# Banded and pooled attention before two expert layers: sets of 58 queries against 64 keys, pooled maximum as bias of the exponential, gate logits with the gates as fixed operand

**Profiler page.** One profiled execution on the slowest core, in us unless ns is written; L12 is line 12 of the kernel. 1 busy time (PEld: TensorE's weight loads), 2 busy tenths in 40 slices (PEclk: granted clock), 3 DMA queues, 4 the chain that ended last, 5 costly groups with the idle time before them and its releaser, 6 DMA issues.

```text
span 770.8 us, 15525 instructions
## 1 busy us (share of the span) xinstructions
PE 722.6 (94%) x4867; PEld 594.3 (77%) x4868; DVE 494.9 (64%) x942; ACT 333.4 (43%) x430; POOL 196.0 (25%) x250
## 2 busy tenths in 40 slices
PE   4699999999999999999999889999999999999993
PEld 3577888878888788888778677688888888888882
DVE  8887997498588979798979668513335413636100
ACT  2344656516264444465526240224446424655221
POOL 3768856011112112121111001011212211222111
PEclk9997999899999999999999989899999999999997
DMA  9966423959244626264644304313535714551100
GB/s 252 277 178 183 135 99 128 332 187 392 79 141 158 228 91 239 81 219 155 252 151 150 136 28 137 124 45 104 205 118 171 249 41 150 182 207 42 53 28 17
DMA packets 46871, 118.35 MB, mean 154 GB/s; under 512 B 6231, under 2 KB 6231, under 8 KB 46128
## 3 DMA queue, kind: packets, MB, share of 16 engines
q1 hardware_dynamic: 35840, 88.40, 35.2%
q0 software_dynamic: 7200, 22.55, 8.5%
q10 hardware_dynamic: 3792, 6.87, 2.4%
HBM read 100.76 MB, written 18.09 MB: 154 GB/s over the span
## 4 chain that ended last, share of the span: by engine, by line
PE 62%; DVE 18%; issue 9%; POOL 3%; DMA 3%; DVEq 2%; ACT 2%; POOLq 0%; SPq 0%; ACTq 0%
PE psum L1161 16%; PE psum L1133 15%; PE psum L1139 8%; PE psum L1166 8%; PE psum L1148 4%; DVE w_lo L742 4%; DVE psum L900 3%; DMA staged<-in_v_rows 2%; PE psum L1119 2%; PE psum L1057 1%; DVE l_now L900 1%; PE psum L1181 1%; DVE hid_lo L889 1%; POOL v_sum L409 1%; PE psum L1064 1%
## 5 line engine op out<-in xcount | busy, mean ns | idle before, releaser
L742 DVE TENSOR_TENSOR w_lo<-staged,w_hi 128x1024 f32 (+1 forms) x128 | 148.1, 1220 | 25.8 <-issue 23.0
L1161 PE MATMUL psum<-w_hi,hid_hi 128*128 128x512 f32 x352 | 141.6, 402 | 4.5 <-ACT hid_hi L596 2.9
L889 DVE TENSOR_TENSOR hid_lo<-psum,hid_hi 128x1024 fp32r<-128x1024 f32 x44 | 53.7, 1221 | 141.1 <-ACT hid_hi L596 141.1
L1133 PE MATMUL psum<-w_hi,x_hi 128*128 128x512 f32 x352 | 142.8, 406 | 1.6 <-ACT x_hi L575 1.6
L1133 PE MATMUL psum<-w_lo,x_hi 128*128 128x512 f32 x352 | 140.1, 398 | 0.0
L1161 PE MATMUL psum<-w_lo,hid_hi 128*128 128x512 f32 x352 | 137.9, 392 | 0.0
L546 ACT ACTIVATE w_hi<-staged 128x1024 f32 (+1 forms) x128 | 125.2, 1048 | 5.6 <-issue 3.7
L569 ACT ACTIVATE y_sb<-psum,gate_list 128x512 f32<-128x512 f32 x44 | 30.3, 690 | 203.1 <-PE psum L1166 200.1
L900 DVE CUSTOM_DVE_ANT_0 psum<-y_sb,wg 128x512 f32<-128x512 f32 x168 | 109.9, 726 | 0.0
L1139 PE MATMUL psum<-w_hi,x_lo 128*128 128x512 f32 x352 | 90.0, 397 | 3.4 <-DVE x_lo L883 3.4
L589 ACT ACTIVATE hid<-psum 128x1024 f32<-128x1024 f32 x44 | 45.2, 1027 | 99.6 <-PE psum L1139 99.6
(11 more groups left out here) (173 smaller groups left out, 907.5 us busy)
## 6 DMA issues: line engine op xcount, KB each, us to landing
staged<-in_moe_w SPq DMA_DIRECT2D x128, 512.0 KB, 5.3
y_rows<-y_sb POOLq DMA_DIRECT2D x22, 256.0 KB, 4.5
v_win<-in_v_rows SPq DMA_DIRECT2D x36, 140.0 KB
kT<-in_k_cols SPq DMA_DIRECT2D x16, 296.0 KB, 9.5
qT<-in_q_cols SPq DMA_DIRECT2D x16, 288.0 KB, 10.8
staged<-in_v_rows SPq DMA_DIRECT2D x8, 576.0 KB
x_rows<-x_out ACTq DMA_DIRECT2D x18, 256.0 KB, 4.0
wg<-in_w_gate_t ACTq DMA_DIRECT2D x1, 2048.0 KB, 9.5
```

What stands on the lines that cost most here:

```text
L742: w.tensor_tensor(w_lo[:, at], staged[:, c * PIECE:(c + 1) * PIECE], w_hi[:, at].bitcast(F32), ALU.subtract).then_inc(lo_done[half], 1)
L889: w.tensor_tensor(lo, psum[:, 2:4, :], hi.bitcast(F32), ALU.subtract).then_inc(hT_lo, 1)
L1133: m.matmul(psum[:, c, :], x_hi[:, i, :], wt[:, o:o + 512], start=(i == 0 and wt is w_hi), stop=False)
L1161: m.matmul(psum[:, 5, :], hid_hi[:, i, :], wt[:, o:o + DM], start=(i == 0 and wt is w_hi), stop=False)
```

**Timings so far.**

| | before |
|---|---|
| median of 3 runs | 774.89 us |
| profiled execution | 772.51 us, its span 770.8 us |
| mean granted clock of TensorE | 0.968 |
| busy over the span: TensorE, VectorE, ScalarE, GpSimd | 94%, 64%, 43%, 25% |
| 0 to 30 us: TensorE, VectorE busy, DMA share | 12.44, 26.02 us, 0.91 |
| 30 to 60 us: TensorE, VectorE, GpSimd busy, DMA share | 28.06, 25.34, 20.58 us, 0.77 |
| 60 to 90 us: TensorE, VectorE busy, granted clock | 28.53, 25.09 us, 0.83 |
| 120 to 150 us: TensorE, VectorE, ScalarE busy | 28.79, 14.97, 17.15 us |

**Task.**

```python
# q, k, v: (4, 8, 576, 64) float32; factor = 4
q_d, k_d, v_d = means over groups of 4 positions             # 144 positions
out_up  = repeat(softmax(q_d @ k_d.T / 8) @ v_d, 4)          # pooled attention
scores  = where(|i - j| < 4, q @ k.T / 8, -1e9)              # band of 7 keys
out     = out_up + softmax(scores) @ v
x = out as (2304, 512)
for layer in 2:                                              # 8 experts, 512 -> 1024 -> 512, top 1
    e = argmax(x @ w_gate); gate = softmax(x @ w_gate)[e]    # layer 1 also: sigmoid(x @ w_output_gate)[e]
    x = gate * (relu(x @ w1[e]) @ w2[e])
```

**Change tried.**

- A local unit has 116 queries: two sets of 58 queries against 64 keys. Each batch has five such units (the last has 112), so there are 20 local units and 36 slots. Two heads lie side by side in 128 columns and are turned by one transposition, 4 for a unit and not 8; the copy out of PSUM is one bank of 128 x 512 and not 70 x 1024. The product with V has 64 rows in each matmul.
- In a pooled unit VectorE only takes the maximum and scales it; ScalarE takes the exponential straight from PSUM in four activations, with the maximum as bias and the row sum accumulated. The keys of two heads are turned in three parts of 80, 128 and 80 keys, and the product with V is three matmuls in place of four.
- Gate logits: the gates are the fixed operand, in four column tiles of 32, the tokens move; ScalarE copies the partial sums, and one more matmul adds them up.
- The sums of V lie in another layout, in seven steps a batch. The order of units and of the V steps is adapted.

```diff
-QS = 64
-KS = QS + 2 * BAND
-SUBS = P // QS
+KS = 64
+QS = KS - 2 * BAND
+SUBS = 2
+UNIT = SUBS * QS
+UNITS_A_BATCH = -(-S // UNIT)
+LOCALS = B * UNITS_A_BATCH
...
     def __init__(self):
-        names = ("p00 p01 p02 p03 l0 l1 p10 l2 p11 l3 p12 p13 l4 p20 l5 p21 l6 p22 l7 p23 l8 "
-                 "l9 p30 l10 p31 l11 p32 l12 p33 l13 l14 l15 l16 l17").split()
+        names = ("p00 p01 p02 p03 l0 l1 p10 l2 p11 l3 p12 l4 p13 l5 p20 l6 p21 l7 p22 l8 p23 l9 "
+                 "p30 l10 p31 l11 p32 l12 p33 l13 l14 l15 l16 l17 l18 l19").split()
         self.units = [("pooled", int(u[1]), int(u[2])) if u[0] == "p" else ("local", int(u[1:])) for u in names]
...
-        for b, slots in ((1, (6, 6, 7, 7, 8, 8)), (2, (10, 11, 12, 13, 14, 15)), (3, (18, 19, 20, 21, 22, 23))):
-            for i, slot in enumerate(slots):
-                self.v_steps[slot].append((b, i // (FACTOR - 1), i % (FACTOR - 1) + 1))
+        for b, slots in ((0, (3, 3, 3)), (1, (6, 6, 7, 7, 8, 8, 9)), (2, (12, 13, 14, 14, 15, 16, 17)),
+                         (3, (19, 20, 21, 22, 22, 23, 24))):
+            for step, slot in enumerate(slots):
+                self.v_steps[slot].append((b, step, step == len(slots) - 1))
         self.n_pooled = {k: sum(u[0] == "pooled" for u in self.units[:k]) for k in range(self.n + 1)}
+        self.tile_after = {}
+        for i in range(TOK_TILES):
+            unit = next(u for u in range(LOCALS) if sum(tokens(u)) >= (i + 1) * P)
+            self.tile_after[self.place(("local", unit))] = i
...
+        sum_rows = sb_early("sum_rows", [P, 2 * E])
+        part_logits = sb_early("part_logits", [P, P])
+        v_win = sb_early("v_win", [P, WINDOWS, SUBS, DM // 2])
+        raw_alone = staged[0:KEYS_ALONE, W1_SIZE:W1_SIZE + FACTOR * DM].rearrange("p (f d) -> p f d", f=FACTOR)
...
+        xT = qT
+        local_out = psum[:, ps_o:ps_o + 2, :].rearrange("p r (a n) -> p (r a) n", a=HP // 2)
...
+                    total = raw_both[:, 0, :].rearrange("p (a d) -> p a d", a=HP).unsqueeze(2).to_broadcast([P, HP, 2, D])
+                    g.tensor_tensor(v_sum_both[:, b % 2, :, :].rearrange("p a (s d) -> p a s d", s=2), total,
+                                    select[:, :].unsqueeze(1).unsqueeze(3).to_broadcast([P, HP, 2, D]),
+                                    ALU.mult).then_inc(v_pooled, 1)
 
             for k in order.slots:
                 if order.unit(k, "local"):
                     shift(k)
                 if order.unit(k - 1):
                     normalise(k - 1)
-                for step in order.v_steps[k]:
-                    sum_v(*step)
...
                 if order.unit(k, "local"):
-                    a.activation(probT[k % 2][:, :, :].rearrange("p (s a) n -> p s (a n)", s=2),
-                                 psum[0:KS, tr:tr + 2, :], ACT.Copy).then_inc(bank_read, 1)
+                    a.activation(turned[k % 2][:, :], psum[:, tr, :], ACT.Copy).then_inc(bank_read, 1)
                 else:
-                    a.activation(dprobT[k % 2][:, :, :, :].rearrange("p s c n -> p s (c n)"),
-                                 psum[0:HALF, tr:tr + 2, 0:2 * SD], ACT.Copy).then_inc(bank_read, 1)
+                    a.activation(turned[k % 2][:, 0:3 * SD], psum[:, tr, 0:3 * SD], ACT.Copy).then_inc(bank_read, 1)
 
             def pooled_out(k):
...
+            def parts_out(i):
+                act.wait_ge(l_mm, i + 1)
+                act.wait_ge(l_sum, i)
+                a.activation(part_logits[:, :], psum[:, logits_bank(i), 0:P], ACT.Copy).then_inc(l_part, 1)
+
             def logits_out(i):
-                act.wait_ge(l_mm, i + 1)
-                a.activation(logits[:, i, :], psum[:, logits_bank(i), 0:2 * E], ACT.Copy).then_inc(l_copy, 1)
+                act.wait_ge(l_sum, i + 1)
+                a.activation(logits[:, i, :], psum[:, logits_bank(i), P:P + 2 * E], ACT.Copy).then_inc(l_copy, 1)
 
             def exps(k):
                 act.wait_ge(s_read, k + 1)
                 if order.unit(k, "local"):
                     act.wait_ge(shifted_in, k + 1 - order.n_pooled[k])
-                    a.activation(prob[k % RING][:, :, 0:KS], prob[k % RING][:, :, 0:KS], ACT.Exp,
-                                 scale=SCALE).then_inc(s_exp, 1)
+                    a.activation(keys[k % RING], keys[k % RING], ACT.Exp, scale=SCALE).then_inc(s_exp, 1)
                 else:
-                    a.activation(dprob[k % RING][:, :, :, 0:SD], dprob[k % RING][:, :, :, 0:SD], ACT.Exp,
-                                 scale=SCALE / FACTOR ** 2).then_inc(s_exp, 1)
+                    if k >= RING:
+                        act.wait_ge(bank_full, k - RING + 1)
+                    for s in range(2):
+                        for c in range(2):
+                            ins = a.activation(dprob[k % RING][:, c, s * SD:(s + 1) * SD], pooled_scores(k)[:, s, c, :],
+                                               ACT.Exp, scale=SCALE / FACTOR ** 2, bias=dmax[:, k % RING, c, s:s + 1],
+                                               accum_out=dsum[:, k % RING, c, s:s + 1])
+                    ins.then_inc(s_exp, 1)
 
             for k in order.slots:
-                if order.unit(k - TURN - 3, "local"):
-                    logits_out(order.units[k - TURN - 3][1])
+                if k - TURN - 3 in order.tile_after:
+                    parts_out(order.tile_after[k - TURN - 3])
                 if order.unit(k - 1):
                     exps(k - 1)
                 if order.unit(k - TURN):
                     probs_out(k - TURN)
-                if order.unit(k - TURN - 2, "local"):
-                    rows_out(order.units[k - TURN - 2][1])
+                if k - TURN - 3 in order.tile_after:
+                    logits_out(order.tile_after[k - TURN - 3])
+                if k - TURN - 2 in order.tile_after:
+                    rows_out(order.tile_after[k - TURN - 2])
...
-                    chain.link(w.tensor_reduce(top, banks, X_AXIS, ALU.max))
-                    w.tensor_tensor(dprob[k % RING][:, :, :, 0:SD], banks,
-                                    top.unsqueeze(3).to_broadcast([HALF, 2, 2, SD]), ALU.subtract).then_inc(s_read, 1)
+                    chain.link(w.tensor_reduce(top, banks.rearrange("p s c n -> p c s n"), X_AXIS, ALU.max))
+                    w.tensor_scalar(top, top, -SCALE / FACTOR ** 2, None, ALU.mult).then_inc(s_read, 1)
...
             def sums(k):
 
                 dve.wait_ge(s_exp, k + 1)
                 if order.unit(k, "pooled"):
-                    total, full = dsum[:, k % RING, :, :], dprob[k % RING][:, :, :, :]
+                    total = dsum[:, k % RING, :, :]
+                    chain.link(w.tensor_scalar(total, total, EPS, None, ALU.add))
                 else:
-                    total, full = row_sum[:, k % RING, :], prob[k % RING][:, :, :]
-                chain.link(w.tensor_reduce(total, full, X_AXIS, ALU.add))
+                    total = row_sum[:, k % RING, :]
+                    chain.link(w.tensor_reduce(total.rearrange("p (b r) -> p b r", r=2), by_head(prob[k % RING][:, :, :]),
+                                               X_AXIS, ALU.add))
                 w.reciprocal(total, total).then_inc(s_inv, 1)
...
-                i = order.units[k][1]
+                at, n = tokens(order.units[k][1])
                 dve.wait_ge(pv, k + 1)
 
                 dve.wait_ge(out_read, k)
-                if i >= 3:
-                    dve.wait_ge(l_mm, i - 2)
-                w.tensor_tensor(xT[i % 3][:, :, :].rearrange("p a (j f) -> p a j f", f=FACTOR),
-                                psum[:, ps_o, :].rearrange("p (a j f) -> p a j f", a=HP, f=FACTOR),
-                                d_out[:, :, i * POOL_COLS:(i + 1) * POOL_COLS].unsqueeze(3).to_broadcast(
-                                    [P, HP, POOL_COLS, FACTOR]), ALU.add).then_inc(out_read, 1)
+                w.tensor_tensor(xT[:, :, at:at + n].rearrange("p a (j f) -> p a j f", f=FACTOR),
+                                local_out[:, :, 0:n].rearrange("p a (j f) -> p a j f", f=FACTOR),
+                                d_out[:, :, at // FACTOR:(at + n) // FACTOR].unsqueeze(3).to_broadcast(
+                                    [P, HP, n // FACTOR, FACTOR]), ALU.add).then_inc(out_read, 1)
...
+                    pe.wait_ge(s_exp if order.unit(k - 2, "pooled") else s_read, k - 1)
                 if order.unit(k, "pooled"):
...
-                        q0, k0 = i * P + half * QS, b * K_COLS + g * QS
+                        q0 = at + half * QS
+                        k0, n = b * K_COLS + q0 - b * S, min(KS, (b + 1) * S - q0)
                         for s in range(2):
                             rows = slice(s * D, (s + 1) * D)
-                            ins = m.matmul(banks[half * QS:(half + 1) * QS, s, pair, :], qT[rows, pair, q0:q0 + QS],
+                            o = (pair // (HP // 2)) * KS
```

(126 more changed lines are left out.)

136 lines of the change are left out of this document (84 added, 52 removed).

**Estimate beforehand.** The prediction took the attention stage to be bound by V loads and GpSimd sums, then VectorE, then TensorE with ScalarE waits. Savings of 1 + 8.5 + 2, about 11 us, gave 763.5 us, range 751 to 774.

**After the run.** Run time went down by 1.4%.

The changed kernel took 762.93 us (median of 4 runs, 760.9 to 765.83) against 774.28 us before (4 runs, 770.43 to 776.78): a ratio of 0.9864, 95% interval 0.9828 to 0.99, so 1.4% faster.

What follows compares the result with a forecast made beforehand.

Steps and rivals of the forecast that it cites:

- What VectorE sheds: Pooled units: subtraction and row sum leave VectorE, two operations of 0.2 us each enter, saving 1.1 us a unit.
- What the local units shed: Attention stage: two more local units cost VectorE about what their narrower operations save, so no gain there.
- The middle: About 60 to 112 us of the attention stage: VectorE sets the pace, 8 pooled units give 8 to 9 us.
- What TensorE sheds: Half the local transpositions, perhaps half the gate logits and some products with V leave TensorE: 25 to 30 us.
- The start: Up to about 57 us: loads and sums of V on GpSimd hardly change, so nothing or 1 us gained.
- The tail: 112 to 145 us: shorter slots for TensorE, but two more slots and two more steps between engines; 2 us gained.
- The other side: Attention stage: pooled exponentials on ScalarE hold back VectorE and score banks, about 779 us; slower by over 1% given 0.10.

**Why the prediction came out, and where its steps were off.**

The forecast was 763.5 us, and 762.93 was measured. The forecast effect was an attention stage 11 us shorter; it was 9.95 us shorter at the filler matmuls (145.22 to 135.27 us), and the expert layers, left alone, passed that on: the first expert matmul came 9.98 us earlier, the end of the span 11.6 us. Where the last 1.6 us come from was not followed up. The sum came out near, but it did so by terms that missed in both directions, and that part is luck.

**Main cause.** The attention stage asks less of VectorE and of TensorE, the two engines that are nearly full in it. Building the change up in three steps, the kernel went from 774.89 to 770.17 us with the smaller local units, their turns, the new layout of V and the new order (4.7 us), to 768.18 with the new gate logits on top (2.0 us), and to 762.93 with the new pooled softmax on top (5.3 us; this last kernel was timed in an earlier series, in which the kernel before was 0.6 us lower). The largest step, the pooled softmax, works through VectorE. It took VectorE's busy time in the stage from 120.56 to 113.33 us. In a stretch of three pooled and three local units late in the stage, with the same work but for the softmax and TensorE at its full clock in both, the time fell from 18.87 to 17.56 us; VectorE was busy for 98% of both, TensorE for 80% and 86%. And with VectorE's waits for GpSimd taken out of that softmax as well, the stretch took 15.92 us and the kernel 759.17 us.

**What VectorE sheds: right engine, wrong size and partly the wrong place.** The prediction took 1.5 us of VectorE's work out of each pooled unit (subtraction and row sum, about 0.75 us each) and put in two tiny operations that it estimated at 0.2 us each, leaving 1.1 us. The tiny operations took 528 and 543 ns on the mean of the 16 units, so that 0.43 us a unit was left; in the stretch above it was 0.44 us. This is the step that failed. The estimate was fair for the operation alone, as it takes 0.15 to 0.17 us when nothing is in the way. What stood in the way was GpSimd. In the trace the scaling of the maximum at 85.64 us took 1.24 us and ended 0.03 us after the GpSimd instruction that had begun at 85.58, while the addition at 90.23 took 0.15 us as GpSimd fell idle. With the input of one taken from PSUM, and the other written as a reduction, both took 0.15 to 0.16 us whatever GpSimd did, the stretch took 15.92 us, and the kernel 759.17 us, 3.8 us less. The Trainium skill, page "SBUF — State Buffer", section "Who interferes with whom", says that VectorE and GpSimd share a pair of ports, which one of them holds for a whole instruction while the other blocks; that a scalar operation of VectorE can take that pair; and that a reduction never does on this chip. The trace and this run agree with it, with 0.15 us free and up to 1.97 us behind two GpSimd instructions. By the same section the one that issues first gets the pair; here the trace differs, as the addition that began at 82.85 us also waited for a GpSimd instruction that began at 83.12.

The forecast gave this gain to the eight pooled units of the middle of the stage and only 1 us to the start. It was the other way round: with the old pooled softmax VectorE was busy for 54.17 us up to the first maximum of batch 2, with the new one for 47.81; from there to the last pooled maximum it was 43.23 and 42.93 us. In that middle the two tiny operations took 1.43 us a unit together, nearly the 1.50 us that they replace.

**What the local units shed: counted as nothing, worth up to 4.7 us.** The prediction said that two more local units cost VectorE what their narrower operations save, which leaves the smaller units without a gain. For VectorE that is nearly so. The three operations on the scores and the addition of the pooled part went from 0.731, 0.736, 0.735 and 0.686 us to 0.682, 0.686, 0.682 and 0.626 us, 0.21 us a unit together, and with 20 units for 18 VectorE's busy time in the stage even rose, from 117.53 to 120.67 us, in the kernel that had only the new local units, V layout and order. Yet that kernel was 4.7 us faster than the one before. What became smaller in it is TensorE's busy time, from 122.05 to 109.29 us. In the kernel before TensorE was the fuller one wherever its clock was low (64 to 76 us: TensorE 12.00 of 12 us, VectorE 9.71), so its relief is the likely cause; local units, V layout and order were not taken apart, and this is not shown.

**The middle: near the forecast by luck.** It shortened by 8.1 us where 8.5 were forecast, though hardly by the operations that the forecast named. Of the 5.2 us that VectorE was busy less in it (48.13 to 42.93), 4.9 are there with the old pooled softmax too. Two things make them up: the middle has one local unit less than before (about 3 us of VectorE's instructions), as the order moved one into the start and two more local units lie in the tail, and the seven that are left are narrower.

**What TensorE sheds: less than said.** The prediction counted 25 to 30 us off TensorE in all. Its busy time in the stage fell by 17.3 us (122.05 to 104.80). The local turns, which were to be halved, went from 21.3 to 14.5 us, and the gate logits, perhaps halved, from 20.0 to 15.4.

**The start.** The prediction left it at 1 us, because its chain runs through loads of V and sums on GpSimd. It gave 1.7 us, with one more local unit in it, and there is more of VectorE in it than was read: with the old pooled softmax put back the first unit of batch 2 came to its maximum at 60.91 us and not at 56.56. The fourth pooled maximum came at 15.43 us with the new softmax and 17.98 with the old, and only after it does VectorE form its share of the first sum of V, for which TensorE waits: 5.9 us with the old softmax. Part of the difference falls into a stretch at half clock. The new first sums of V took back part: from the end of the pooled units to the first local one VectorE needed 5.0 us (16.79 to 21.77) and before the change 3.8 us (19.41 to 23.21).

**The tail.** Forecast 2 us, measured 0.1, with two more local units in it; this term missed too. A round of the last local units did become shorter: the gate matmuls followed each other at 3.55 us before (131.96, 135.51 and 139.06 us) and at 2.39 us now. But the additional units filled it up: from 104 to 120 us VectorE was busy for 15.5 of 16 us and TensorE for 15.1, so VectorE was as full here as in the middle. What limits the very end now is a circle of short steps: ScalarE's copy of the rows (0.61 us), the matmuls of the gates (0.47), the copy of the partial logits (0.29), their sum (0.40), the turn of the next rows (0.50), round in 2.39 us. Here is one round from the chain of waits of the changed kernel:

```profile
130.74 0.61 ACT x_out L553
131.35 0.04 issue
131.39 0.47 PE psum L1132 x8
131.88 0.29 ACT part_logits L560
132.17 0.04 issue
132.21 0.40 PE psum L1138 x2
132.61 0.50 PE psum L1119 x4
133.13 0.61 ACT x_out L553
```

The two steps that the new gate logits add to this circle, which the forecast held against them, are in it, and yet the new form is the faster one: with the old gate logits the tail took 34.10 us where the new ones gave 33.42, both at full clock and with the old pooled softmax. On the kernel's time the new gate logits were worth 2.0 us beside the old pooled softmax and 5.5 us beside the new one.

**TensorE's clock.** No term of the forecast named it. Every kernel here had stretches in the attention stage in which the granted clock stood near 0.5 (1.2 GHz), and they lay in other places in each: 52 to 56 and 60 to 76 us before, 44 to 52 and 64 to 76 after, 44 to 56 with the old pooled softmax; with the old gate logits the clock dipped six times, the last at 136 to 144 us. At the lower clock the 32 matmuls of a local unit's scores took 1.06 us and at the higher 0.62. This is why differences of whole parts of the stage mislead by some us, and why a stretch at the same clock was used beside them. How much of the 5.5 us for the gate logits, and of the 4.7 us for the local units, is clock stays open.

**The other side.** The strongest way to a slower kernel was to be that a pooled unit's exponentials on ScalarE, now eight short instructions, hold back VectorE and the score banks. They do take longer, 36.1 us of ScalarE in place of 10.8 for the 16 units (64 activations of 374 ns and 64 reads of the sum of 201 ns), and TensorE waited for them for 5.4 us ahead of pooled scores. But with the old form put back the kernel was 5.3 us slower, so that this costs less than it brings.

**What to carry to other kernels.**

Find the full engine of the very stretch, and price what replaces a large operation there with the waits that it can meet and not by its size alone: a VectorE operation on 72 x 4 numbers cost 0.53 us on the mean, as it had to wait for GpSimd instructions of 1.0 to 1.3 us. Give such small operations an input in PSUM or write them as a reduction, when GpSimd is busy at the same time. To weigh parts of a change, compare equal work at equal granted clock, and count the instructions of both stretches: here a fourth addition made up 0.61 us of a difference of 1.67. In a stretch in which VectorE was full, work saved on TensorE showed 0.01 us, while over the whole kernel it was worth 2.0 us.

**What the runs showed of the hardware.**

- A scalar operation of VectorE with input and output in SBUF waits for the GpSimd instruction under way, and once for two in a row (1.97 us at 32.98 us, ending 0.02 us after the second). The same operation with its input in PSUM took 157 to 159 ns in all 16 cases. VectorE's additions of two SBUF tiles show the same: of the first sums of V before the change, one that began while GpSimd was idle took 0.66 us, and the next two, begun with GpSimd at work, 1.52 and 1.63 us for the same size.
- An activation of 72x144 from PSUM with a row sum cost 374 ns and then 201 ns for reading the sum; two follow each other at a distance of 0.36 us, so that four take 1.4 us where one of 72x576 without the sum took 0.68 us.
- Four 128-row matmuls with 32 columns of fixed operand each, into four column tiles, took 0.42 us together at full clock; the four with the tokens as fixed operand took 1.06 us.
